# All heads' decay sums from one small load, spread over the partitions by TensorE, and the first q and k copied in two parts

**Profiler page.** One profiled execution on the slowest core, in us unless ns is written; L12 is line 12 of the kernel. 1 busy time (PEld: TensorE's weight loads), 2 busy tenths in 40 slices (PEclk: granted clock), 3 DMA queues, 4 the chain that ended last, 5 costly groups with the idle time before them and its releaser, 6 DMA issues. The chain is left out here.

```text
span 575.8 us, 9450 instructions
## 1 busy us (share of the span) xinstructions
PE 556.1 (97%) x3634; PEld 503.1 (87%) x3634; DVE 335.8 (58%) x667; ACT 297.3 (52%) x590; POOL 55.6 (10%) x66
## 2 busy tenths in 40 slices
PE   7799999999799899999999999999999999999995
PEld 3477777778799899999999999989989999999994
DVE  4657778887844565574846557486643533444342
ACT  4677778873844445473635546366543433333331
POOL 7213111100542000000000000000000200011001
PEclk8989999999999899999999999999999999999998
DMA  5799472420375163525446462244200100001001
GB/s 137 199 284 208 114 201 77 125 75 1 120 241 191 42 213 113 220 83 210 150 160 209 140 220 74 73 147 135 85 1 0 56 0 2 0 12 45 0 1 55
DMA packets 51245, 63.64 MB, mean 111 GB/s; under 512 B 30528, under 2 KB 30560, under 8 KB 51200
## 3 DMA queue, kind: packets, MB, share of 16 engines
q1 hardware_dynamic: 48304, 57.34, 32.6%
q0 software_dynamic: 1520, 4.77, 2.3%
q10 hardware_dynamic: 1376, 0.92, 0.6%
HBM read 58.25 MB, written 4.77 MB: 109 GB/s over the span
## 5 line engine op out<-in xcount | busy, mean ns | idle before, releaser
L284 DVE TENSOR_TENSOR slot<-stage,slot 128x1024 fp32r<-128x1024 f32 x80 | 95.8, 1221 | 21.1 <-ACT slot L277 21.1
L1000 ACT ACTIVATE act_t<-ps,half 128x384 f32<-128x384 f32 x48 | 27.9, 581 | 108.5 <-PE ps L790 108.5
L277 ACT ACTIVATE slot<-stage 128x1024 fp32r<-128x1024 f32 x80 | 81.8, 1051 | 2.2 <-DMA stage<-in_moe_w_out_dram 2.0
L1305 DVE SCALAR_TENSOR_TENSOR act_t<-act_t 128x384 f32<-128x384 f32 x48 | 26.8, 559 | 90.7 <-ACT act_t L1000 90.7
L728 PE MATMUL ps<-xe,slot 128*128 128x288 f32 x256 | 76.1, 297 | 2.7 <-DVE xe L1245 2.0
L729 PE MATMUL ps<-xe,slot 128*128 128x288 f32 x256 | 76.3, 298 | 0.0
L730 PE MATMUL ps<-xe,slot 128*128 128x288 f32 x256 | 76.0, 297 | 0.0
L728 PE MATMUL ps<-hid,slot 128*128 128x288 f32 x256 | 75.6, 295 | 0.0
L729 PE MATMUL ps<-hid,slot 128*128 128x288 f32 x256 | 75.6, 295 | 0.0
L730 PE MATMUL ps<-hid,slot 128*128 128x288 f32 x256 | 75.3, 294 | 0.0
L958 ACT ACTIVATE hid<-ps 128x288 fp32r<-128x288 f32 x64 | 26.3, 410 | 92.9 <-PE ps L730 92.3
(11 more groups left out here) (170 smaller groups left out, 1048.8 us busy)
## 6 DMA issues: line engine op xcount, KB each, us to landing
stage<-in_moe_w_dram SPq DMA_DIRECT2D x32, 1024.0 KB, 5.2
cb<-c_scratch SPq DMA_DIRECT2D x7, 576.0 KB, 4.1
stage<-in_moe_w_in_dram SPq DMA_DIRECT2D x6, 512.0 KB, 3.8
stage<-in_moe_w_out_dram SPq DMA_DIRECT2D x6, 512.0 KB, 3.7
x_sorted<-x_scratch SPq DMA_DIRECT2D x9, 258.0 KB, 4.5
q_nat<-in_q_dram SPq DMA_DIRECT2D x16, 128.0 KB, 2.6
v_nat<-in_v_dram SPq DMA_DIRECT2D x16, 128.0 KB, 4.1
cb<-c_scratch SPq DMA_DIRECT2D x14, 144.0 KB, 4.6
```

Source lines behind the costliest of these rows:

```text
L277: nc.scalar.activation(s[:, 0, at], stages[n_buf][:, at], ACT.Copy).then_inc(w_hi, 1)
L284: nc.vector.tensor_tensor(s[:, 1, at], stages[stage_of(g)[0]][:, at], s[:, 0, at].bitcast(F32), ALU.subtract).then_inc(w_lo, 1)
```

**Starting point.**

| | before |
|---|---|
| median of three runs | 577.12 us |
| the profiled execution | 577.62 us |
| span of its trace | 575.8 us |
| PE busy | 556.1 us, 97% of the span |
| DVE, ACT, POOL busy | 335.8, 297.3, 55.6 us |
| mean granted PE clock | 0.988 of full speed |
| moved by DMA | 63.64 MB |

**Computes.**

```python
# attention with decay: B, H, S, D = 2, 8, 576, 64
scores = scale * np.matmul(q, k.transpose(0, 1, 3, 2))
log_f = np.log(np.clip(f, 0.0001, 1.0))
cum = np.cumsum(log_f, axis=-1)
decay = cum[:, :, :, None] - cum[:, :, None, :]
causal = np.triu(np.ones((S, S), dtype=bool), k=1)
scores = np.where(causal, -1000000000.0, scores + decay)
scores = scores - np.max(scores, axis=-1, keepdims=True)
attn = np.exp(scores)
attn = attn / (np.sum(attn, axis=-1, keepdims=True) + 1e-09)
attn_out = np.matmul(attn, v)
# then: tokens routed to one of 8 experts (two products each), then a dense layer of two products
```

**Change tried.** The broadcast load of f is gone. ACT issues the 36 KB load of all heads first, then the full key tiles of pair 0; the last key tile's load goes to SP, behind the loads of q, whose two small parts now follow the two large ones. ACT runs Ln once on one column as soon as its loads are issued, then Ln on the 16 rows; DVE clips and scans the 16 rows at once (L1061 and L1064 in the new numbering). PE then spreads the sums of heads 0 and 1 over 128 partitions (`spread_sums`): a product of two rows of the identity, one column of them repeated 128 times, by the two rows of sums, into banks 4 and 5. It does columns 0 to 255 before the transposes of pair 0 and the other 320 after them, in place of the 8 products of `spin`. ACT copies head 0's, DVE head 1's, each in two parts (`first_sums`). ACT copies q of pair 0 in two parts, and DVE instead of ACT copies k of pair 0 in two parts, with semaphores of their own (`q0_sb`, `k0_sb`), so that scores of tiles 0 and 1 need the first parts only. The transposes of pair 1 move from steps 0 and 1 to steps 1 and 2. In SP's list the store of the sums goes ahead of pair 1, and the decay rows of pair 1 go ahead of pair 2. The diff, without the semaphores' declarations, the split of `load_keys` into the full tiles and the last one, and one wait that was renumbered:

```diff
@@ -326,10 +330,12 @@
                 for hh in range(2):
                     sp.dma_start(q_nat[:, p % 2, 0:LAST, D * hh:D * hh + D],
                                  q[b, h + hh, 0:Q0[LAST], :].rearrange("(t p) d -> p t d", p=P)).then_inc(qk_in[p % 2], 16)
+                for hh in range(2):
                     sp.dma_start(q_nat[64 * hh:64 * hh + 64, p % 2, LAST, D * hh:D * hh + D],
                                  q[b, h + hh, Q0[LAST]:S, :]).then_inc(qk_in[p % 2], 16)
                 if p >= 1:
-                    load_keys(sp, p)
+                    load_keys_full(sp, p)
+                load_keys_last(sp, p)
...
@@ -350,15 +356,14 @@
                              ).then_inc(v_in[p % 2], 16)
             load_pair(0)
-            sp.wait_ge(f0_in, 16)
+            sp.wait_ge(f_steps, 3)
+            sp.dma_start(c_dram[:, :], fl[:, 0, :]).then_inc(c_out, 16)
             sp.wait_ge(qk_in[0], 112)
             load_pair(1)
             load_v(0)
-            sp.wait_ge(f_steps, 3)
-            sp.dma_start(c_dram[:, :], fl[:, 0, :]).then_inc(c_out, 16)
-            load_pair(2)
             sp.wait_ge(c_out, 16)
             load_decay(1)
+            load_pair(2)
             load_v(1)
             load_chunk(sp, 0)
             load_pair(3)
...
@@ -423,7 +428,8 @@
-            pool.wait_ge(f0_sum, 2)
+            pool.wait_ge(c0_a, 2)
+            pool.wait_ge(c0_v, 2)
             for hh in range(2):
                 g.tensor_copy(cb[64 * hh:64 * hh + 64, 0, 2, :], cb[64 * hh:64 * hh + 64, 0, hh, :]).then_inc(c0_joint, 1)
                 pool.wait_ge(c0_joint, hh + 1)
...
@@ -517,8 +523,11 @@
             def score(n):
                 p, t = divmod(n, NT)
-                if t == 0:
-                    pe.wait_ge(qk_sb, 2 * p + 2)
+                if n in (0, 2):
+                    pe.wait_ge(q0_sb, n // 2 + 1)
+                    pe.wait_ge(k0_sb, n // 2 + 1)
+                if t == 0 and p >= 1:
+                    pe.wait_ge(qk_sb, 2 * p)
                 if n >= 1:
                     pe.wait_ge(maxed, units_to(n - 1))
...
@@ -582,42 +591,55 @@
             pe.wait_ge(ones_set, 1)
+            def spread_sums(a, b):
+
+                for hd in range(2):
+                    last = mm(bank(4 + hd, b - a), ident[0:2, hd:hd + 1].to_broadcast([2, P]), fl[0:2, 0, a:b], start=True, stop=True)
+                return last
+
             spin(14, 2)
             pe.wait_ge(masks, 1)
+            pe.wait_ge(f_steps, 3)
+            spread_sums(0, 256).then_inc(c0_ps, 1)
             pe.wait_ge(zeros, 4)
             pe.wait_ge(qk_in[0], 112)
             transposed(0, 0)
             transposed(0, 1)
-            spin(8, 4)
+            pe.wait_ge(c0_a, 1)
+            pe.wait_ge(c0_v, 1)
+            spread_sums(256, S).then_inc(c0_ps, 1)
             score(0)
             score(1)
             for n in range(STEPS + 1):
                 p, t = divmod(n, NT)
                 if n == 0:
-                    spin(4, 5)
+                    pe.wait_ge(q0_sb, 2)
+                    spin(4, 6)
+                if n == 1:
+                    pe.wait_ge(c0_a, 2)
+                    pe.wait_ge(c0_v, 2)
                 if n >= 1:
                     probs_t(n - 1)
                 more = p + 1 < PAIRS
-                if t == 0 and more:
+                if t == (1 if p == 0 else 0) and more:
                     pe.wait_ge(qk_in[(p + 1) % 2], 112 * ((p + 1) // 2 + 1))
                     if p == 0:
+                        pe.wait_ge(q0_sb, 2)
+                    elif p == 1:
                         pe.wait_ge(qk_sb, 2)
-                    elif p == 1:
-                        pe.wait_ge(qk_sb, 4)
                     else:
                         pe.wait_ge(xl_sb, 2 * (p - 1))
                     if p >= 1:
                         pe.wait_ge(o1_sb, 2 * p)
                     transposed(p + 1, 0)
-                if t == 1:
-                    if p >= 1:
-                        times_v_second(p - 1, 0, 5)
-                    if more:
-                        pe.wait_ge(qk_sb, 2 * (p + 1) + 1)
-                        transposed(p + 1, 1)
+                if t == 1 and p >= 1:
+                    times_v_second(p - 1, 0, 5)
+                if t == (2 if p == 0 else 1) and more:
+                    pe.wait_ge(qk_sb, 2 * p + 1)
+                    transposed(p + 1, 1)
                 if t == 2 and p >= 1:
                     if more:
-                        pe.wait_ge(qk_sb, 2 * (p + 1) + 2)
...
@@ -831,15 +853,24 @@
-            act.dma_start(cb[:, 0, 0:2, :], f[0, 0:2, :].partition_broadcast(P)).then_inc(f0_in, 16)
             act.dma_start(fl[:, 0, :], f.rearrange("b h s -> (b h) s")).then_inc(f_in, 16)
-            load_keys(act, 0)
-            act.wait_ge(f0_min, 1)
-            A.activation(ot[:, :, 0:S], cb[:, 0, 0:2, :], ACT.Ln).then_inc(f0_log, 1)
+            load_keys_full(act, 0)
+            act.wait_ge(cols, 2)
+            A.activation(rowsum[:, 1, 0, 0:1], rowsum[:, 1, 0, 0:1], ACT.Ln).then_inc(f_log, 1)
             act.wait_ge(f_steps, 2)
             A.activation(fl[:, 1, :], fl[:, 0, :], ACT.Ln).then_inc(f_log, 1)
-            act.wait_ge(cols, 2)
+            act.wait_ge(f_log, 1)
             A.activation(rowsum[:, 1, 0, 0:1], rowsum[:, 1, 0, 0:1], ACT.Exp).then_inc(f_log, 1)
+
+            def first_sums(a, b):
+
+                act.wait_ge(c0_ps, 1 if a == 0 else 2)
+                A.activation(cb[:, 0, 0, a:b], bank(4, b - a), ACT.Copy).then_inc(c0_a, 1)
+
+            first_sums(0, 256)
+            act.wait_ge(qk_ps, 1)
+            for a, b in ((0, 256), (256, QT)):
+                A.activation(q_t[:, 0, a:b], bank(6, b - a, a), ACT.Copy, scale=-float(D) ** -0.5).then_inc(q0_sb, 1)
...
@@ -871,10 +902,9 @@
-            qk_copy(0, 0)
-            qk_copy(0, 1)
             for u, hd in units(0):
                 exponent(0, u, hd)
+            first_sums(256, S)
             for n in range(STEPS + 1):
...
@@ -886,8 +916,9 @@
                     cut_hi(*EARLY_HI[n])
-                if t <= 1 and p + 1 < PAIRS:
-                    qk_copy(p + 1, t)
+                j = t - 1 if p == 0 else t
+                if j in (0, 1) and p + 1 < PAIRS:
+                    qk_copy(p + 1, j)
...
@@ -1026,21 +1057,30 @@
             V.memset(ones, 1.0).then_inc(f_steps, 1)
-            dve.wait_ge(f0_in, 16)
-            V.tensor_scalar(cb[:, 0, 0:2, :], cb[:, 0, 0:2, :], 1.0e-4, 1.0, ALU.max, ALU.min).then_inc(f0_min, 1)
             dve.wait_ge(f_in, 16)
             V.tensor_scalar(fl[:, 0, :], fl[:, 0, :], 1.0e-4, 1.0, ALU.max, ALU.min).then_inc(f_steps, 1)
             dve.wait_ge(f_steps, 2)
-            dve.wait_ge(f0_log, 1)
-            for hd in range(2):
-                V.tensor_tensor_scan(cb[:, 0, hd, :], ones, ot[:, hd, 0:S], 0.0, ALU.mult, ALU.add).then_inc(f0_sum, 1)
+            dve.wait_ge(f_log, 2)
+            V.tensor_tensor_scan(fl[:, 0, :], ones[0:BH], fl[:, 1, :], 0.0, ALU.mult, ALU.add).then_inc(f_steps, 1)
+
+            def first_sums(a, b):
+
+                dve.wait_ge(c0_ps, 1 if a == 0 else 2)
+                V.tensor_copy(cb[:, 0, 1, a:b], bank(5, b - a)).then_inc(c0_v, 1)
+
+            first_sums(0, 256)
+            dve.wait_ge(qk_ps, 2)
+            for a, b in ((0, 256), (256, S)):
+                V.tensor_copy(k_t[:, 0, a:b], bank(2, b - a, a)).then_inc(k0_sb, 1)
             def maximum(n, u, hd):
                 p, t = divmod(n, NT)
                 dve.wait_ge(scores, n + 1)
                 if p == 0 and t == 0:
-                    dve.wait_ge(f0_sum, hd + 1)
+                    dve.wait_ge(c0_a if hd == 0 else c0_v, 1)
+                elif p == 0 and t == 2:
+                    dve.wait_ge(c0_a if hd == 0 else c0_v, 2)
                 elif p == 0 and t == LAST:
                     dve.wait_ge(c0_joint, 2)
                 elif t == 0 and hd == 0:
...
@@ -1082,8 +1122,7 @@
             for u, hd in units(0):
                 maximum(0, u, hd)
-            dve.wait_ge(f_log, 1)
-            V.tensor_tensor_scan(fl[:, 0, :], ones[0:BH], fl[:, 1, :], 0.0, ALU.mult, ALU.add).then_inc(f_steps, 1)
+            first_sums(256, S)
             for n in range(STEPS + 1):
```

More of the change, by code:

```diff
@@ L310, in load_keys, with load_keys_last @@
                               k[b, h + hh, 0:Q0[LAST], :].rearrange("(t p) d -> p t d", p=P)).then_inc(qk_in[p % 2], 16)
+        def load_keys_last(eng, p):
+            b, h = divmod(2 * p, HEADS)
             eng.dma_start(k_nat[0:64, p % 2, LAST].rearrange("p (h d) -> p h d", h=2),
@@ L635, in _ @@
                     else:
-                        pe.wait_ge(qk_sb, 4)
+                        pe.wait_ge(qk_sb, 2)
                     times_v_first(p, 1, 7)
```

6 lines of the change are left out of this document (4 added, 2 removed).

**Effect.** The changed kernel took 574.87 us in the median of 11 runs (571.08 to 575.76), the kernel before, in 11 runs beside it, 577.39 us (576.0 to 579.22). The medians differ by 2.5 us. The profiled execution took 575.42 us with a span of 573.6 us, against 577.62 and 575.8: 2.2 us less, at the same mean granted clock of 0.988.

What follows compares the result with a forecast made beforehand. PE, busy 97%, bounds the kernel, so only its waits and slow clock can be won: -4.2 us at the third score, -6.3 at pair 2, 1.2 given back to decay rows, -5.1 in all: 572.0 us for 577.1, range 569.0 to 575.2.

Steps and rivals of the forecast that it cites:

- The small load: Kernel start: fl issued at 0.75 lands at 3.1, sums stand at 6.1, just hidden behind PE's warm-up ending at 6.31.
- No drain at the table switches: ScalarE start: Ln table ready at 3.6 by the trace; the skill's 1.38 us drain would mean 0.85 us less gain.
- The spreading products: PE start: two two-row products priced from a 64x256 score pair, 0.70 us for 256 columns and 0.85 for 320.
- The first score: Pair 0 on PE: starts at 9.4 instead of 13.07, -3.7 us, including eight removed warm-up products (2.71 us).
- No pause of PE and no low clock: PE start: pair 0's last SyncE load lands at 6.2, so transposes run from 7.1 to 8.55 without waiting, 0.71 each.
- SyncE's queue and pair 1's decay rows: Terms -1.65, -1.4, -0.4: first weight chunk at 20.3, 3.4 us earlier; VectorE's 1.09 us wait goes; -6.3 at pair 2's first score.
- What is late next: Pair 2's decay rows land 4.6 us earlier, at 38.6; next score at 39.05; 1.2 us given back, leaving -5.1.
- From there PE's own pace carries it to the end: After pair 2's decay-row wait, the whole -5.1 us reaches the end: 572.0 us for 577.1.
- late decay rows and a slow PE: Rival, 20%: pair 2's decay rows gain only 3.4 us, PE stands 2.4 and pays 1.4 for low clock: -2.5, 574.6.
- More than the sum: Rival, 20%: pair 2's decay rows come in time or the low clock at 190 us vanishes: -7, 570.1 us.
- The late load: Rival, 6%: fl lands as late as before, clip at 6.87, sums at 9.9, PE idle 3.5 us: -1.5, 575.6.
- the late sums: Rival, 5%: sums 0.85 us late on ScalarE ahead of Ln, PE's first spread at 7.25: -4.3, 572.8 us.

Runs made afterwards that it cites:

- Two row groups: Changed kernel with pair 2's decay rows ahead of two weight chunks, three later-stage warm-up edits, and head 1's spread in another 32-row group: 569.92 us, ratio 0.9865.
- before with the warm-up: Kernel before, with warm-up products added ahead of the fifth selection and second expert and 4 removed ahead of the ranking: 575.84 us, ratio 0.9976.
- decay rows early: Changed kernel with pair 2's decay rows loaded ahead of the second and third weight chunks: 572.68 us, ratio 0.9895.
- everything but the change: Kernel before without its eight spins, with pair 2's decay rows ahead of two chunks and the three later-stage warm-up edits: 574.45 us, ratio 0.9940.
- the pair with the warm-up: Changed kernel and kernel before, both with warm-up added ahead of the fifth selection and second expert, 4 products fewer ahead of the ranking: 571.96 and 575.84 us.
- the warm-up edits: Products added ahead of the fifth selection and second expert, 4 removed ahead of the ranking; on the changed kernel 571.96 us, on before 575.84 us.
- old SyncE order: Changed kernel with the store of the sums back behind pair 1 and v, and pair 2's q and k ahead of pair 1's decay rows: 574.41 us, 0.9932.
- the other three edits: On the changed kernel: pair 2's decay rows ahead of two chunks, later-stage warm-up, spreads in different 32-row groups; together 569.92 us, ratio 0.9865.
- twice the spreads: Changed kernel with each spreading product done twice, same result: 579.62 us in 1 run.

**Why the prediction was right in direction and twice too large.**

**The small load: right.** It had landed by 3.29 (3.1 forecast), the scan ended at 5.93 (6.1), and the store and pair 1's issue followed at once. The clip took 0.45, not the 0.85 of the earlier trace rows. Ln, at 0.67, and the scan, at 1.34, were as their rows.

**No drain at the table switches: right.** 1.28 us, and an ACTIVATE 0.01 to 0.02 us later, as in the earlier trace rows. The Trainium skill's 1.38 us of drain ("ScalarE: Activation LUTs", What ACT_TABLE_LOAD costs) is in no trace of this case.

**The spreading products: mis-sized.** From start to start they held PE 1.06 and 1.27 us, 0.78 more together than the 0.70 and 0.85 of the sum. The row chosen as nearest, the score of two heads, was not of this kind: its two heads stand in different halves of the rows. "Two row groups" shows it: 0.70 and 0.81. The step also left out that the warm-up need not end at 6.31: its 14 products took 5.94 us in the first trace and 4.88 in the second, both at a granted clock of 1.00, so that the spread started at 6.93 and at 6.08. Why they differ stays open.

**The first score: 10.50 and 9.62 for 9.4.** With it pair 2's first score came at 35.59 and 36.12, where 6.3 us earlier than 41.05 would be 34.75. Not decisive, since pair 2's second score waited for decay rows or nearly did: pair 3 starts at 51.04 and 50.93 from the two.

**"No pause of PE and no low clock": wrong.** Five of six traces of the changed kernel with each spread done once in one row group have a low stretch from 11 or 12 to 15 us, with no wait above 0.60 us ahead of it. Nor does a pause always bring it: the prediction took this from two pauses, but in before with the warm-up PE stood 1.87, 1.99 and 1.85 us (ahead of 8.34, 26.52 and 43.64) and the clock stayed up. The low stretch costs 1.4 us where PE is the bound. In the changed kernel most of this lies beside the wait for pair 2's decay rows: pair 2 at 36.12 with it and at 35.59 without, pair 3 at 50.93 and 51.04.

**SyncE's queue and pair 1's decay rows: right.** Chunk at 20.20 (20.3), the wait of 1.09 us gone. The prediction's three terms give its 3.4 us only if the store's 0.4 is a gain like the other two; it is one, since the store's new place is already in the 6.75.

**What is late next: right, but the number by luck.** Pair 2's decay rows at 38.31 and the score at 38.88 (38.6 and 39.05); pair 3 at 51.04 (50.9). The prediction had them gain the queue's 3.4 us and part of 1.6 us of earlier transfers. In the traces their issue moved by 5.87 us, more than the chunk ahead of them (3.53), and then they took 9.1 us to land instead of 8.8, behind the same chunks; ahead of two chunks they take 4.4. So what holds them is above all their place behind the chunks. Taking the wait away alone, in "decay rows early", did not move pair 3, because the low clock at 12 us had by then used up that time; taking both away moved it to 49.26.

**"From there PE's own pace carries it to the end": the step that failed.** The 4.91 us were there at 129.6 us and 2.2 at the end. Two stretches at the lower level in the routing took 2.7. A second trace has neither and keeps 4.7. That is the account of the one profiled execution. It does not explain the median: the mean granted clock of the eleven executions behind it is 0.990, and that of the kernel before in the three later batches 0.989 to 0.990 (for the first batch only the profiled execution's, 0.988, is on record). PE's pace is not the kernel's own: its mean granted clock differs from execution to execution, and time goes with it. Of the executions of the two kernels, those with a mean clock of 0.991 took 577.27 us before (9 runs) and 573.44 after (10), those with 0.988 578.44 (10) and 575.42 (5), and at 0.996 one of the changed kernel took 571.08. So at an equal clock the change is worth 3.0 to 3.8 us. These executions are of several chips; on the one chip where both kernels' clocks are on record, the medians at 0.991 are 577.02 (3) and 572.90 (6), 4.1 apart. And the mean clock is a rough measure, since it holds the low time of the last microseconds, 1 to 4 us in the traces, which costs nothing. The run of "everything but the change" gives 3.4, the pair with the warm-up 3.9, both with a mean clock 0.002 higher in the changed kernel.

That leaves 1.0 to 2.1 us between the forecast and the value at an equal clock, and its cause is open, since the like traces with no low stretch in the routing differ by 4.7 and 4.2 us. One explanation is argued, not shown: the low stretches of the kernel before at 9 and 31 us lie beside waits and cost little (0.3 for the second, by its second trace), so that at an equal mean clock the changed kernel has its low stretches where they cost their full price. Whether the change makes those in the routing likelier stays open: of the traces without the warm-up edits, two of five of the changed kernel and its variants have one there, and none of four of the kernel before and its variants, which is too few to tell.

**The rivals.** The median of -2.5 is by its number "late decay rows and a slow PE", but not by its mechanism, which only the old SyncE order showed. The kernel came out at that rival's number by chance. "More than the sum" is not reached by the changed kernel alone; with the other three edits -7.9 is. The late load, the late sums and the slower case did not come about.

**What to carry to other kernels.**

A start that is brought forward is worth what the next fixed event lets through: here the landing of decay rows set pair 3 at 55.4 to 55.9 for first scores from 11.3 to 13.2, so look first for the transfer behind the wait, and at what was issued ahead of it: the same rows landed 9.1 us after issue behind two 1 MB chunks and 4.4 ahead of them. Put two products with few rows of contraction into different row groups (0.70 us instead of 1.12 here), and take their price from a row that has the same groups, not only the same columns. And where PE is 97% busy, judge an edit of half a per cent by many executions, and by traces compared at a like granted clock, since one execution's low stretches are worth as much as the edit.

**What the runs showed of the hardware that was not expected.**

- The clock went low without a pause of more than 0.60 us: at 11 to 12 us in five of the six traces of changed kernels with one row group, after two-row spreads, transposes and 64-row scores; with twice the spreads from 8 us on, until 21.75; and at 133 us in the middle of the routing. And it stayed up over pauses of 1.87, 1.99 and 1.85 us in before with the warm-up. In that trace and in the one with two row groups there was no low stretch before PE's last product.
- A load of 144 KB landed 9.1 us after its issue behind two 1 MB loads of the same queue, and 4.4 us after it with these two behind it, both at 26 to 30 us. The 16 DMA engines were busy at both times.
- Two float32 products with two rows of contraction by 256 columns took 1.12 us in the same rows and 0.70 in different row groups; by 320 columns 1.34 and 0.81.
- One kernel's executions spread over 5 us (572.78 to 577.87 in 12 runs), and about 1.1 us goes with each 0.002 to 0.003 of mean granted clock (578.44 at 0.988, 577.27 at 0.991, 576.23 at 0.993).
- A clip of 16x576 took 0.45 us at 3.29 and 0.85 at 6.87, beside other traffic. Why was not tried.
